# One stationary tile with high and low weights for the last 64 queries of each head, and a new order of work inside a head

### What is the reference?

```python
q_pool = q.reshape(B, H, S // 2, 2, D).mean(axis=3)          # 4, 8, 576, 64
scores = (1 / sqrt(D)) * q_pool @ k.transpose(0, 1, 3, 2)    # 576 x 1152 a head
scores = scores - max(scores, axis=-1)
attn = exp(scores); attn = attn / (sum(attn, axis=-1) + 1e-9)
x = (attn @ v)  -> tokens x (heads * D)                      # 2304 x 512
h = x @ w_in                                                 # 2304 x 1024
e = exp(h - max(h)); solu = h * e / (sum(e) + 1e-9)
out = (layernorm(solu) * g_ln) @ w_out                       # 2304 x 512
```

### What does the change do?

For the fifth query tile the stationary tile of TensorE is 128 columns wide and now holds the 64 high weights beside the 64 low weights of the same queries. `p_high` gets 640 columns for each key tile instead of 576, and one DMA a head, issued by SyncE once all low parts of the head are there, copies the 64 last low columns of each of the nine key tiles into the new columns. The two matmuls by values and ones, and by low values, then serve both parts, so the third matmul is left out for this query tile. The sums of the high and of the low weights come out in different halves of the partitions. `normalize` stores them unscaled (`rdenom` is 1 there) and keeps their denominators in `tail_sum`. After the last head two DMAs bring the upper halves down, and VectorE adds and scales them among the projections, before ScalarE fetches the last two token tiles. Beside this the order of calls in the steps of all four compute engines is new, and the exponentials of key tiles 4 to 8 stand in the next step of ScalarE. Two buffers grow or shrink to match, and the fill of `kT_one` comes after the first split of the queries. Left out below are the declarations of buffers and semaphores and the renaming of `weights_of` to `high_of` and `low_of` in the calls.

```diff
@@ -130,11 +134,11 @@
         v_scale = sb("v_scale", [P, UH], fp32, attn)
         chunk_max = sb("chunk_max", [P, 2, QT, NCH], fp32, attn)
         neg_max = sb("neg_max", [P, 2, QT], fp32, attn)
-        p_high = sb("p_high", [P, 2, KT * SQ + HALF], fp16, attn)
-        p_low = sb("p_low", [P, 2, KT * SQ + HALF], fp16, attn)
+        p_high = sb("p_high", [P, 2, KT * QPAD], fp16, attn)
+        p_low = sb("p_low", [P, 2, KT * SQ], fp16, attn)
         p_dve = sb("p_dve", [P, len(IN_SBUF), SQ], fp32, attn)
         p_pool = sb("p_pool", [P, PRING, SQ], fp32, attn)
-        denom = sb("denom", [P, QT], fp32, attn)
+        denom = sb("denom", [P, FULL], fp32, attn)
         rdenom = sb("rdenom", [P, QT], fp32, attn)
         tr_ps = pb("tr_ps", [P, 512], attn)
         smax_ps = [pb(f"smax_ps{r}", [P, 512], attn) for r in range(2)]
...
@@ -280,8 +292,11 @@
         x_view = x_all[:, :].rearrange("p (b h j d) -> p b h j d", b=B, h=H, j=QT)
-        def weights_of(part, r, t):
-            return part[:, r, t * SQ:(t + 1) * SQ]
+        def high_of(r, t):
+            return p_high[:, r, t * QPAD:t * QPAD + SQ]
+
+        def low_of(r, t):
+            return p_low[:, r, t * SQ:(t + 1) * SQ]
         block = keep.enter_context(nc.Block())
@@ -315,7 +330,17 @@
                                      neg_max[0:rows, r, j:j + 1],
                                      allow_slow_non_contiguous=True).then_inc(m_moved[r], 16)
-                n = n + 2
+                n = n - 1
+                if n.within(0, HEADS):
+                    r = n.j % 2
+                    sp.wait_ge(dve_low, n.count(lambda m: len(DVE_LO) * (m + 1)))
+                    sp.sem_inc(sp_pass, 1)
+                    sp.wait_ge(pool_low, n.count(lambda m: len(POOL_LO) * (m + 1)))
+                    sp.dma_start(p_high[:, r, :].rearrange("p (t c) -> p t c", c=QPAD)[:, :, SQ:QPAD],
+                                 p_low[:, r, :].rearrange("p (t c) -> p t c", c=SQ)[:, :, FULL * P:SQ],
+                                 ).then_inc(low_moved[r], 16)
+
+                n = n + 3
                 r = n.j % 2
                 if n.within(0, HEADS):
                     if n.within(2, HEADS):
@@ -336,12 +361,17 @@
                     sp.dma_start(qT_high[0:D, s:s + 2, :].bitcast(fp32),
                                  qT_high[D:P, s:s + 2, :].bitcast(fp32)).then_inc(q_doubled[s // 2], 16)
-            steps(sp, load, 0, 2 * UH, HEADS - UH, HEADS + 4, UH)
+            steps(sp, load, 0, 2 * UH, HEADS - UH, HEADS + 5, UH)
             sp.wait_ge(scored, KT * HEADS)
             for c in range(KF // 2):
                 sp.dma_start(w_out_raw[:, 2 * c:2 * c + 2, :],
                              w_out.rearrange("(t p) n -> p t n", p=P)[:, 2 * c:2 * c + 2, :]).then_inc(wo_loaded[c], 16)
+
+            sp.wait_ge(x_stored, HEADS)
+            sp.dma_start(x_more[:, :, :], x_all[HALF:P, :].rearrange("p (n j d) -> p n j d", j=QT, d=D)[:, :, FULL, :],
+                         ).then_inc(tails_moved, 16)
+            sp.dma_start(tail_more[:, :], tail_sum[HALF:P, :]).then_inc(tails_moved, 16)
             def store(m):
                 if not m.within(0, TILES):
...
@@ -481,17 +511,17 @@
             def step(n):
-                split_v(n - 1)
-                split_k(n + 2)
-                low_part(n - 1, 0)
-                if n.j % 2 == 0:
-                    split_q(n + 2)
-                low_part(n - 1, 1)
                 low_part(n - 1, 2)
                 low_part(n - 1, 3)
+                split_v(n)
+                split_k(n + 3)
+                low_part(n, 0)
                 begin_projections(n + 1, 0)
+                if n.j % 2 == 0:
+                    split_q(n + 4)
                 begin_projections(n + 1, 1)
                 begin_projections(n, 2)
+                low_part(n, 1)
             attention(pool, step)
...
@@ -609,16 +639,29 @@
             def step(n):
+                exp_full(n - 1, 4)
+                place_k(n + 1, 0)
+                exp_high(n - 1, 5)
+                exp_full(n - 1, 5)
+                exp_high(n - 1, 6)
+                exp_full(n - 1, 6)
+                place_k(n + 1, 1)
                 move_first_maxima(n)
+                begin_projections(n, 0)
+                exp_high(n - 1, 7)
+                exp_full(n - 1, 7)
+                place_k(n + 1, 2)
+                exp_high(n - 1, 8)
+                exp_full(n - 1, 8)
                 if n.j % 2 == 0:
                     place_q(n + 2, 0)
+                begin_projections(n, 2)
                 exp_high(n, 0)
-                begin_projections(n, 0)
+                begin_projections(n, 1)
                 exp_full(n, 0)
-                exp_high(n, 1)
-                begin_projections(n, 2)
                 if n.j % 2 == 0:
                     place_q(n + 2, 1)
+                exp_high(n, 1)
                 exp_full(n, 1)
                 exp_high(n, 2)
                 if n.j % 2 == 0:
@@ -626,20 +669,7 @@
                 exp_full(n, 2)
                 exp_high(n, 3)
                 exp_full(n, 3)
-                place_k(n + 2, 0)
                 exp_high(n, 4)
-                exp_full(n, 4)
-                exp_high(n, 5)
-                place_k(n + 2, 1)
-                begin_projections(n, 1)
-                exp_full(n, 5)
-                exp_high(n, 6)
-                exp_full(n, 6)
-                exp_high(n, 7)
-                exp_full(n, 7)
-                exp_high(n, 8)
-                exp_full(n, 8)
-                place_k(n + 2, 2)
             attention(act, step)
@@ -665,6 +695,7 @@
                     x = m.j + 3
                     act.wait_ge(x_turned, x - 1)
+                    act.wait_ge(x_tails, 2 * (x - WHOLE + 1))
                     for half in range(2):
                         rows = slice(half * HALF, (half + 1) * HALF)
                         last = nc.scalar.activation(x_tile[rows, x % 2, :].rearrange("p (h d) -> p h d", h=H),
@@ -684,13 +715,10 @@
         def _(dve):
             nc.vector.memset(qT_low[HALF:P, :, :].bitcast(fp32), SHIFT_PART)
-            for part in (p_high, p_low):
-                nc.vector.memset(part[:, :, KT * SQ:KT * SQ + HALF], 0.0)
             nc.vector.memset(averaging[:, :], 1.0 / P)
+            nc.vector.memset(rdenom[:, FULL:QT], 1.0)
             nc.vector.memset(v_parts[:, :, :, VW - 1:VW], 1.0)
             nc.vector.memset(chunk_max[:, :, :, :], 0.0)
-            nc.vector.memset(kT_one[HALF:P, :, :].bitcast(fp32), 1.0).then_inc(fills, 1)
-            dve.wait_ge(fills, 1)
             dve.wait_ge(q_loaded[0], 16)
             nc.vector.tensor_tensor(q_sum[:, :, :], q_raw[:, 0, :, 0, :], q_raw[:, 0, :, 1, :],
...
@@ -777,10 +808,12 @@
                 scale = v_scale[:, m.j % UH:m.j % UH + 1]
                 dve.wait_ge(pv_done, m.count(lambda h: QT * (h + 1)))
                 sums = pv_ps[:, 0:QT * XW].rearrange("p (j d) -> p j d", d=XW)
-                nc.vector.tensor_scalar(denom[:, :].unsqueeze(2), sums[:, :, D:XW], P_EPS, scale,
+                nc.vector.tensor_scalar(denom[:, :].unsqueeze(2), sums[:, 0:FULL, D:XW], P_EPS, scale,
                                         ALU.add, ALU.mult).then_inc(denom_done, 1)
+                nc.vector.tensor_scalar(tail_sum[:, bass.ds(m.number, 1)], sums[:, FULL, D:XW], P_EPS / 2, scale,
+                                        ALU.add, ALU.mult)
                 dve.wait_ge(denom_done, m.count(lambda h: h + 1))
-                nc.vector.reciprocal(rdenom[:, :], denom[:, :]).then_inc(recip_done, 1)
+                nc.vector.reciprocal(rdenom[:, 0:FULL], denom[:, :]).then_inc(recip_done, 1)
                 dve.wait_ge(recip_done, m.count(lambda h: h + 1))
                 nc.vector.tensor_tensor(
                     x_all[:, bass.ds(m.number * (QT * D), QT * D)].rearrange("p (j d) -> p j d", d=D),
@@ -849,38 +882,38 @@
             def step(n):
+                reduce_scores(n + 1, 6)
+                reduce_scores(n + 1, 7)
+                low_part(n, 0)
+                reduce_scores(n + 1, 8)
+                begin_projections(n, 7)
+                reduce_scores(n + 1, 9)
+                reduce_scores(n + 1, 10)
+                reduce_scores(n + 1, 11)
+                reduce_scores(n + 1, 12)
                 low_part(n, 2)
-                begin_projections(n, 7)
                 reduce_scores(n + 1, 13)
                 reduce_scores(n + 1, 14)
-                finish_max(n + 1)
                 low_part(n, 4)
                 begin_projections(n, 8)
+                begin_projections(n, 2)
+                finish_max(n + 1)
                 reduce_scores(n + 2, 0)
                 reduce_scores(n + 2, 1)
+                begin_projections(n, 9)
+                row_vmax(n + 1)
                 reduce_scores(n + 2, 2)
-                begin_projections(n, 2)
                 reduce_scores(n + 2, 3)
-                row_vmax(n + 1)
                 low_part(n, 6)
```

(111 more changed lines are left out.)

### Where does the old version spend its time?

One profiled execution on the slowest core, in us unless ns is written; L12 is line 12 of the kernel. 1 busy time (PEld: TensorE's weight loads), 2 busy tenths in 40 slices (PEclk: granted clock), 3 DMA queues, 4 the chain that ended last, 5 costly groups with the idle time before them and its releaser, 6 DMA issues.

```text
span 749.1 us, 21205 instructions
## 1 busy us (share of the span) xinstructions
PE 703.1 (94%) x7496; PEld 597.9 (80%) x7496; DVE 574.1 (77%) x1109; ACT 487.7 (65%) x889; POOL 403.2 (54%) x375
## 2 busy tenths in 40 slices
PE   3799999999999999999999999979899999999996
PEld 2578888888888888888888888868688888888884
DVE  6698888988988889889888898986665656565552
ACT  3588888889888888898888878865132323222321
POOL 3587967879779778787797787551000101010000
PEclk9899999999999999999999999999999999999998
DMA  4332343224323432243245412203001010101011
GB/s 164 104 97 65 99 114 78 82 65 124 95 63 83 122 79 79 67 123 95 63 118 141 138 32 49 50 1 114 15 14 29 14 28 14 28 14 29 15 28 28
DMA packets 41893, 51.68 MB, mean 69 GB/s; under 512 B 24768, under 2 KB 24768, under 8 KB 41856
## 3 DMA queue, kind: packets, MB, share of 16 engines
q1 hardware_dynamic: 41632, 51.18, 26.2%
q10 hardware_dynamic: 224, 0.00, 0.0%
HBM read 32.51 MB, written 4.72 MB: 50 GB/s over the span
## 4 chain that ended last, share of the span: by engine, by line
PE 65%; ACT 12%; DVE 10%; issue 9%; DMA 2%; ACTq 0%; SPq 0%; DVEq 0%; POOL 0%; POOLq 0%
PE y_ps L1166 12%; PE h_ps L1044 12%; PE st_ps L989 8%; PE smax_ps L965 8%; PE st_ps L990 6%; PE pv_ps L1012 5%; PE pv_ps L1014 4%; PE pv_ps L1013 4%; ACT p_high L553 3%; ACT qT_low L539 2%; ACT qT_high L543 2%; DVE chunk_max L724 2%; ACT p_pool L573 2%; PE zt_ps L1146 2%; PE tr_ps L927 2%
## 5 line engine op out<-in xcount | busy, mean ns | idle before, releaser
L724 DVE TENSOR_REDUCE chunk_max<-smax_ps 128x1 f32<-128x384 f32 (+1 forms) x473 | 244.3, 550 | 27.3 <-PE smax_ps L965 19.8
L553 ACT ACTIVATE p_high<-st_ps 128x576 f16<-128x576 f32 x288 | 188.2, 653 | 55.9 <-PE st_ps L990 53.8
L447 POOL TENSOR_TENSOR p_low<-p_pool,p_high 128x576 f16<-128x576 f32 x128 | 172.3, 1355 | 95.0 <-ACT p_pool L573 94.9
L989 PE MATMUL st_ps<-qT_high,kT_both 128*128 128x288 f32 x576 | 183.7, 332 | 11.4 <-DVE p_low L751 6.1
L965 PE MATMUL smax_ps<-kT_both,qT_high 128*128 128x384 f32 (+1 forms) x473 | 164.2, 376 | 3.3 <-DMA qT_high<-qT_high 1.4
L1012 PE MATMUL pv_ps<-v_parts,p_high 128*128 128x65 f16 x1440 | 160.1, 195 | 4.3 <-DVE x_all L785 4.3
L990 PE MATMUL st_ps<-qT_low,kT_one 128*128 128x288 f32 x576 | 163.2, 297 | 0.0
L1013 PE MATMUL pv_ps<-v_parts,p_high 128*128 128x64 f16 x1440 | 157.9, 193 | 0.0
L1014 PE MATMUL pv_ps<-v_parts,p_low 128*128 128x65 f16 x1440 | 157.0, 194 | 0.0
L1012 PEld LDWEIGHTS pv_ps<-v_parts,p_high 128*128 128x128 f16 x1440 | 130.5, 98 | 29.6 <-issue 12.5
L989 PEld LDWEIGHTS st_ps<-qT_high,kT_both 128*128 128x128 f32 x576 | 109.4, 190 | 32.8 <-DVE p_low L751 17.6
(11 more groups left out here) (92 smaller groups left out, 1233.7 us busy)
## 6 DMA issues: line engine op xcount, KB each, us to landing
k_raw<-in_k SPq DMA_DIRECT2D x32, 288.0 KB, 3.4
q_raw<-in_q SPq DMA_DIRECT2D x16, 576.0 KB, 4.5
v_raw<-in_v SPq DMA_DIRECT2D x32, 288.0 KB, 3.3
kT_one<-kT_both SPq DMA_DIRECT2D x32, 288.0 KB, 4.3
out<-y_sb SPq DMA_DIRECT2D x36, 128.0 KB, 2.3
qT_high<-qT_high SPq DMA_DIRECT2D x15, 288.0 KB, 3.2
w_in_raw<-in_w_in SPq DMA_DIRECT2D x4, 512.0 KB, 5.1
w_out_raw<-in_w_out SPq DMA_DIRECT2D x4, 512.0 KB, 6.4
```

What stands on the lines that cost most here:

```text
L447: nc.gpsimd.tensor_tensor(weights_of(p_low, r, t), p_pool[:, s, :], weights_of(p_high, r, t), ALU.subtract).then_inc(pool_low, 1)
L553: nc.scalar.activation(weights_of(p_high, r, t).rearrange("p (g c) -> p g c", g=2), scores_of(n, t), ACT.Exp, scale=SM_SCALE)
L724: nc.vector.reduce_max(chunk_max[0:rows, m.j % 2, j, c:c + 1], maxima_bank(m, o)[0:rows, 0:CW], AX.X).then_inc(smax_reduced, 1)
L989: nc.tensor.matmul(bank, kT_both[:, r, keys], qT_high[:, s, queries], start=True, stop=False)
```

### What were the times without the change?

| | before |
|---|---|
| median of 3 runs | 749.58 us (745.97 to 749.58) |
| the profiled execution | 750.94 us, span in the trace 749.1 us |
| TensorE matmuls, busy | 703.1 us, 94% of the span |
| VectorE, busy | 574.1 us, 77% |
| ScalarE, busy | 487.7 us, 65% |
| GpSimd, busy | 403.2 us, 54% |
| mean granted clock of TensorE | 0.985 |

### Faster or slower?

Slower: a run takes 1.2% more time than it did.

The changed kernel takes 757.18 us (median; 756.23 to 759.34) against 748.55 us for the kernel before on the same chip. The ratio is 1.0125, with a 95% interval from 1.0088 to 1.0161: it is slower by about 1.2%, where 739.5 us had been forecast. The profiled execution took 759.34 us.

What follows compares the result with a forecast made beforehand. The prediction took TensorE to bound the attention part. From 749.6 us it took 9.0 for removed matmuls, added 1 for the end and took 2 for the new order: 739.6 us, stated as 739.5 us, range 728 to 748 us.

Steps and rivals of the forecast that it cites:

- TensorE sets the pace in the loop: Attention loop: TensorE busy 96.2 and 97.3 us of two 100 us stretches, the other engines some 10% less.
- Nine matmuls a head at 31 ns, 9.0 us in all: TensorE in attention: nine matmuls fewer a head save 0.28 us, 9.0 us over 32 heads, all on the path.
- The new order gives back 2 us: Attention: reordered calls recover 2 us of about 21 us of TensorE waits behind exponentials and low parts over 480 us.
- The end costs 1 us: After the last head: tail sums wait for two DMAs and use VectorE among projections, adding 1 us.
- The rival of the prediction: Each head waits 0.4 us more at TensorE for score bank or low part: 754 us; slower by over 0.5%: 0.12.

### Why was the prediction wrong?

**Main cause of the result: the code of TensorE's attention loop no longer stayed on the chip.** The forecast was 739.5 us (728 to 748 us), and 757.18 us were measured. Its sum had no term for where the code lies. The change shortened the code ahead of the loop by 38 instructions and so moved the loop, by all the runs show over a border between two blocks of code. At each of its five turns back TensorE then waited 3.05 to 3.36 us for its own code, 15.7 us in all, and at each gap the clock was at half for 3.4 to 10.2 us, some 37 us in all. With 38 idle instructions (increments of an unused semaphore) put back ahead of the loop and nothing else altered, the kernel took 727.15 us instead of 757.18: 30.0 us. How much of the 14 us beyond the gaps is the half clock was not separated. The kernel before, moved by 72 idle instructions, went from 749.63 to 777.86 us with five gaps at the same turns, about 3 us of it from a later start. In these two kernels and in a third, the changed one moved by 16 instructions only (764.61 us), code packets of 16,384 bytes ran through the whole loop, 38, 37 and 37 between 155 and 425 us; in the four kernels without the gaps there were none.

What the runs do not show is where the borders lie and how many blocks stay. The Trainium skill ("Runtime: NRT & Kernel Launch", Instruction fetch mechanics) gives blocks of 16 KiB with 256 instructions, and 2048 instructions for TensorE. The packets' size agrees, 16,384 bytes. An estimate from that page's 256 and 2048 instructions: a loop over seven blocks stays and one over eight does not, with one more block fetched ahead. All seven kernels agree with it if a border lies between instructions 1465 and 1487 of TensorE's stream, and the one seven blocks on between 3257 and 3279: the loops that stayed lie between the two, the others reach over one of them. The same section says that a taken branch to a target outside the current window of two blocks stalls; for TensorE the measurement decides otherwise, since the kernel before turned back some 1,750 instructions with no packet and no such gap.

**"TensorE sets the pace in the loop": held, and it is why the gap was on the path.** It was busy for 96 to 97% of the loop before, and in the changed kernel, from 150 to 250 us, for 91.5 us instead of 97.3; the other engines did less there too.

**"Nine matmuls a head at 31 ns, 9.0 us in all": half held.** The spacing was read rightly, but not all of it became time. With the shared tile alone and the loop's code in place, in the old order, the kernel gained 4.5 us (745.10 against 749.63), and a head of the loop took 14.81 us instead of 15.00: 0.19 and not 0.28 us. In the new order it was 14.36 against 14.56 us. The waits of the weight loads answer for the difference: between 155 and 425 us they add up to about 1.66 us a head in the kernel before and 1.78 with the shared tile in the old order, 1.23 and 1.31 in the new one. So some 0.1 us a head that TensorE no longer worked it waited, mostly for low parts and exponentials. VectorE and ScalarE, which make them, were busy for 87 to 90% of the loop. That it is these engines' own pace which takes the time back was not tested.

**"The new order gives back 2 us": the term that was far too small.** The new order alone took 730.21 against 749.70 us, 19.5 us less. In the profiled executions (727.6 against 749.1 us) 5 us of the difference lie before head 4 (3.3 of them before the first exponential of head 0), 2 us in heads 4 to 7, 9 us in heads 8 to 27 (14.56 against 15.00 us each), and 5 us behind head 28. In this last part a wait of TensorE of 3.65 us for a low part of VectorE, at 502.75 us in the kernel before, is gone. The prediction had summed only two groups of waits in the loop, 15.7 us in 350 us, and taken a tenth of them for the whole attention part. In the loop the weight loads' waits fell by 0.43 us a head, from 1.66 to 1.23, almost the whole 0.44 us that a head became shorter. What went was not the two groups as a whole: those for low parts rose from 6.7 to 11.3 us in 270 us, while the waits of the transposes for ScalarE, 6.9 us and not in the prediction's sum, and those for the full exponentials of GpSimd's key tiles, 6.0 us, fell to nothing; 4.0 us for those of VectorE's key tiles came instead.

**"The end costs 1 us": about right for the tail sums, open for the rest.** The first matmul of the second layer waited 3.3 us instead of 2.55 for VectorE, with 0.6 us of tail sums ahead of its low part. The eight additions and scalings of 0.68 us later on, at 680.9 to 695.7 us, brought no wait of TensorE over 0.4 us. From head 28 to the end the shared tile took 298.1 against 298.7 us in the old order, but 295.9 against 293.3 in the new one. One wait of 2.07 us for the maxima of the last head lies in that, with 3.4 us of half clock behind it. In the changed kernel as it was built that wait was absent, and this part still took 295.5 us; why was not found.

**The rival of the prediction, 0.4 us more of waiting in each head, with pieces of 128 bytes that hold up the loads, 754 us in all: did not come.** The new DMA landed in 3.1 us (median), the shared tile with the DMA was 4.5 us faster than the kernel before in the old order, and with the loop's code in place the waits of a head were shorter than before, 1.31 against 1.66 us. That 754 us lies near the measured 757 is luck.

The sum as measured: 749 - 19.5 (order) - 3 (shared tile with its end) + 30 (code) = 756.5 us, against 757.2. Its terms are differences between kernels that follow one another, so that it had to close; it shows the sizes and is no proof. The step that failed is one that is not in the prediction: it put the move of TensorE's code at nothing, and that cost 30 us. The second is the order, put at 2 us and worth 19.5. With the first undone by idle instructions the changed kernel took 727.15 us, 12 us less than forecast and just below the range.

### What carries over to other kernels?

When a loop's body is as long as this one (1,686 to 1,758 instructions of TensorE), an edit ahead of it can cost more than a scheduling gain: look at the instruction packets in the loop before anything else, and at idle time put down to "issue" that returns once a turn. Here packets that went on after the first turn meant that code was fetched again. A few idle instructions ahead of the loop, at a point where the engine waits anyway, moved it; they belong to the change. Judge two orders of work only with the loop in place in both, since otherwise a gain of 3% can read as a loss of 1%, as it did here.

### What did the runs show of the hardware?

- TensorE holds a loop of up to 1,758 instructions without fetching code again when it lies well, and loses one of 1,686 when it lies badly. The loss was 4.5 to 7.7 us a turn (time from head 4 to head 28, against the same kernel with its loop in place, over five turns), with a gap of 3.0 to 3.8 us and a half clock for 3.4 to 10.2 us at each.
- With the changed kernel moved by 16 instructions, each turn has two gaps, 3.0 to 3.6 and 1.9 to 2.4 us, three matmuls apart.
- A single gap of TensorE of 2.07 us, before the last head in the changed kernel moved by 38, had 3.4 us of half clock behind it; the gaps of 1.4 us in the changed kernel had none.
- Many increments of a semaphore on TensorE are not free: 72 of them delayed its first matmul from 9.0 to 11.95 us. An estimate from this is 0.17 us each, if they began at 0 us. With 38 the first matmul came at 8.5 us, against 8.9 us without them.
